# Chunked delta-rule attention: the residual product in two f16 parts of A, the first inverse level by a block transposition, and a new order of the loop

## What was changed

- The product A x1 is made of two products of 16-bit operands: a_h (A rounded to f16) and a_l (the rest, in f16), each against x1, which is now stored in bf16. Before, it was one f32 product per head. GpSimd makes a_l in a new subtraction over 128x1024 elements.
- Level 0 has no matmuls. GpSimd's masked tt_cur is turned over by one VectorE transposition of the tile (128x1024 f16, in blocks), which writes t_cur; t_cur has two buffers.
- The order of the calls in the loops of TensorE, ScalarE, VectorE and GpSimd is changed. The second half of the new outputs, turn_x and keep_y move one iteration later. The products of pair 3 of unit n+1 are stored before level 5 instead of after it. GpSimd's difference and low_part of unit n-1 follow the work on a_h, tt_cur and a_l of unit n.

```diff
--- before.py
+++ after.py
@@ -116,10 +116,11 @@
     kq_t = sb("kq_t", [P, B, HP, 2 * P])
     aq = sb("aq", [P, B, H, 2 * P])
     a_h = sb("a_h", [P, 2, H, P], F16)
-    t_cur = sb("t_cur", [P, H, P], F16)
+    a_l = sb("a_l", [P, 2, H, P], F16)
+    t_cur = sb("t_cur", [P, 2, H, P], F16)
     tt_cur = sb("tt_cur", [P, 2, H, P], F16)
     p_cur = sb("p_cur", [P, N_TT, H, P], F16)
-    x1 = sb("x1", [P, H, D])
+    x1 = sb("x1", [P, H, D], BF16)
     d1 = sb("d1", [P, H, D])
     resid = sb("resid", [P, H, D])
     resid_hl = sb("resid_hl", [P, 2, H, D], BF16)
@@ -128,7 +129,6 @@
     y_tile = sb("y_tile", [P, DM])
     y_sq = sb("y_sq", [P, DM])
     x_t = sb("x_t", [P, KD, P])
-    ident_h = sb("ident_h", [P, P], F16)
     newt = ctx.enter_context(nc.psum_tensor("newt", [P, 2, 512], F32))
     newtt = ctx.enter_context(nc.psum_tensor("newtt", [P, 512], F32))
     front_ps = ctx.enter_context(nc.psum_tensor("front_ps", [P, 2, 512], F32))
@@ -159,6 +159,8 @@
     s_g_ps = sem("s_g_ps")
     s_aq = sem("s_aq")
     s_ah = sem("s_ah")
+    s_al = sem("s_al")
+    s_first = sem("s_first")
     s_tt0 = sem("s_tt0")
     s_p_ps = [sem("s_p_ps0"), sem("s_p_ps1")]
     s_t_ps = [sem("s_t_ps0"), sem("s_t_ps1")]
@@ -254,7 +256,7 @@
                 return
             pool.wait_ge(s_krn, n + 1)
             if n == 0:
-                pool.wait_ge(s_setup, 3)
+                pool.wait_ge(s_setup, 2)
             wait(pool, s_t3_ps, 4 * n - 4)
             pool.tensor_tensor(k_pad[:, n % 2, :, 0:D], k_raw[:, n % B],
                                norms[:, 6, :].unsqueeze(2).to_broadcast([P, H, D]), ALU.mult).then_inc(s_kpad, 1)
@@ -269,9 +271,16 @@
             if not there(n):
                 return
             pool.wait_ge(s_aq, 4 * n + 4)
-            wait(pool, s_p_ps[1], LEVELS * (n - 1))
+            wait(pool, s_ax_ps, n - 1)
             pool.tensor_tensor(a_h[:, n % 2], aq[:, n % B, :, 0:P], ident.unsqueeze(1).to_broadcast([P, H, P]),
                                ALU.subtract).then_inc(s_ah, 1)
+
+        def low_a(n):
+
+            if not there(n):
+                return
+            pool.wait_ge(s_ah, n + 1)
+            pool.tensor_tensor(a_l[:, n % 2], aq[:, n % B, :, 0:P], a_h[:, n % 2], ALU.subtract).then_inc(s_al, 1)
 
         def first_tt(n):
 
@@ -300,11 +309,12 @@
         for n in range(-3, NP + 3):
             if n == -1:
                 pool.memset(x_all[:, :, :], 0.0).then_inc(s_clear, 1)
-            difference(n - 2)
-            low_part(n - 2)
             scale_k(n + 1)
             half_a(n)
             first_tt(n)
+            low_a(n)
+            difference(n - 1)
+            low_part(n - 1)
 
     @block.tensor
     def _(pe):
@@ -344,33 +354,23 @@
         def newton_p(n, level):
             if not there(n):
                 return
-            if level == 0:
-                pe.wait_ge(s_ah, n + 1)
+            if level == 1:
+                pe.wait_ge(s_first, n + 1)
             for hf in range(2):
-                if level == 1:
-                    pe.wait_ge(s_p[hf], LEVELS * n + 1)
-                elif level:
+                if level > 1:
                     pe.wait_ge(s_t[hf], N_T * n + level - 1)
                 for j in range(4):
                     h = 4 * hf + j
-                    if level == 0:
-                        mm = pe.matmul(newt[:, hf, j * P:(j + 1) * P], a_h[:, n % 2, h], ident_h[:, :],
-                                       start=True, stop=True)
-                    else:
-                        mm = pe.matmul(newt[:, hf, j * HB:(j + 1) * HB], a_h[:, n % 2, h],
-                                       even_blocks(t_cur[:, h:h + 1], level), start=True, stop=True)
+                    mm = pe.matmul(newt[:, hf, j * HB:(j + 1) * HB], a_h[:, n % 2, h],
+                                   even_blocks(t_cur[:, n % 2, h:h + 1], level), start=True, stop=True)
                 mm.then_inc(s_p_ps[hf], 1)
 
         def newton_t(n, level):
             if not there(n):
                 return
-            if level == 1:
-                pe.wait_ge(s_tt0, n + 1)
-                wait(pe, s_tt, N_TT * n)
-            else:
-                pe.wait_ge(s_tt, N_TT * n + level - 1)
+            wait(pe, s_tt, N_TT * n + level - 1)
             for hf in range(2):
-                pe.wait_ge(s_p[hf], LEVELS * n + level + 1)
+                pe.wait_ge(s_p[hf], N_TT * n + level)
                 if level < LEVELS - 1:
                     for j in range(4):
                         h = 4 * hf + j
@@ -407,9 +407,13 @@
             if not there(n):
                 return
             pe.wait_ge(s_x1, n + 1)
+            if hf == 0:
+                pe.wait_ge(s_al, n + 1)
             for h in range(4 * hf, 4 * hf + 4):
-                mm = pe.matmul(back_ps[:, 1, h * D:(h + 1) * D], aq[:, n % B, h, 0:P], x1[:, h],
-                               start=(h == 0), stop=(h == H - 1), skip_group_check=True)
+                for part, a_part in enumerate((a_h, a_l)):
+                    mm = pe.matmul(back_ps[:, 1, h * D:(h + 1) * D], a_part[:, n % 2, h], x1[:, h],
+                                   start=(h == 0 and part == 0), stop=(h == H - 1 and part == 1),
+                                   skip_group_check=True)
             if hf == 1:
                 mm.then_inc(s_ax_ps, 1)
 
@@ -471,40 +475,39 @@
                                start=(kd == 0), stop=(kd == KD - 1))
             mm.then_inc(s_lg_ps, 1)
 
-        pe.wait_ge(s_setup, 3)
+        pe.wait_ge(s_setup, 2)
         for n in range(-3, NP + 3):
-            newton_p(n, 0)
             turn(n + 1, 1)
+            new_outputs(n - 2, 1)
             solve(n - 1)
-            route(n - 2)
             newton_p(n, 1)
             products(n + 1, 1)
+            apply_a(n - 1, 0)
             newton_t(n, 1)
-            apply_a(n - 1, 0)
+            apply_a(n - 1, 1)
+            turn_x(n - 2)
             newton_p(n, 2)
-            apply_a(n - 1, 1)
+            turn(n + 1, 2)
             newton_t(n, 2)
-            turn(n + 1, 2)
+            route(n - 2)
             newton_p(n, 3)
             products(n + 1, 2)
             newton_t(n, 3)
+            turn(n + 1, 3)
+            newton_p(n, 4)
+            correct(n - 1)
+            products(n + 1, 3)
+            newton_t(n, 4)
             old_outputs(n - 1)
-            newton_p(n, 4)
-            turn(n + 1, 3)
-            correct(n - 1)
-            newton_t(n, 4)
-            products(n + 1, 3)
             newton_p(n, 5)
+            turn(n + 2, 0)
             update(n - 1)
             newton_t(n, 5)
-            new_outputs(n - 1, 0)
-            turn(n + 2, 0)
-            new_outputs(n - 1, 1)
+            products(n + 2, 0)
             newton_p(n, 6)
             start_values(n)
-            products(n + 2, 0)
             newton_t(n, 6)
-            turn_x(n - 1)
+            new_outputs(n - 1, 0)
 
     @block.scalar
     def _(act):
@@ -541,7 +544,7 @@
             if level < LEVELS - 1:
                 for hf in range(2):
                     act.wait_ge(s_t_ps[hf], N_T * n + level)
-                    act.copy(even_blocks(t_cur[:, HALF[hf]], level), blocks_of(newt[:, hf, 0:4 * HB], level))\
+                    act.copy(even_blocks(t_cur[:, n % 2, HALF[hf]], level), blocks_of(newt[:, hf, 0:4 * HB], level))\
                        .then_inc(s_t[hf], 1)
 
         def newton_tt(n, level):
@@ -598,35 +601,34 @@
             act.copy(logits[:, n, :], y_ps[:, KD * P:KD * P + E]).then_inc(s_lg, 1)
 
         for n in range(-3, NP + 3):
-            keep_xt(n - 2)
-            store_turned(n + 1, 1)
             keep_x1(n - 1)
+            keep_y(n - 2)
             newton_t(n, 1)
             newton_tt(n, 1)
-            keep_logits(n - 2)
-            square_k(n + 3)
+            keep_xt(n - 2)
+            store_turned(n + 1, 2)
             newton_t(n, 2)
-            store_turned(n + 1, 2)
             newton_tt(n, 2)
             high_part(n - 1)
+            keep_logits(n - 2)
             newton_t(n, 3)
             newton_tt(n, 3)
             store_turned(n + 1, 3)
             newton_t(n, 4)
+            square_k(n + 3)
+            newton_tt(n, 4)
+            store_turned(n + 2, 0)
+            newton_t(n, 5)
+            newton_tt(n, 5)
+            square_y(n - 2)
+            newton_tt(n, 6)
             root(n + 3)
-            newton_tt(n, 4)
-            newton_t(n, 5)
-            square_y(n - 2)
-            store_turned(n + 2, 0)
-            newton_tt(n, 5)
-            keep_y(n - 1)
             high_rhs(n)
-            newton_tt(n, 6)
+            store_turned(n + 2, 1)
 
     @block.vector
     def _(dve):
         dve.wait_ge(s_const, 16)
-        dve.tensor_copy(ident_h[:, :], ident).then_inc(s_setup, 1)
         dve.wait_ge(s_small, 32)
         dve.tensor_tensor_reduce(out=y_sq[0:E, :], in0=emb_rows[:, :], in1=emb_rows[:, :], scale=1.0, scalar=0.0,
```

(41 more changed lines are left out.)

## What the kernel has to compute

```python
k_n = k / (np.linalg.norm(k, axis=-1, keepdims=True) + 1e-06)
state = np.zeros((B, H, D, D), dtype=np.float32)
for t in range(S):
    kt, vt, bt = (k_n[:, :, t], v[:, :, t], beta[:, :, t, None])
    y[:, :, t] = np.einsum('bhd,bhde->bhe', q[:, :, t], state)
    v_old = np.einsum('bhde,bhd->bhe', state, kt)
    state = state + bt[:, :, :, None] * np.einsum('bhd,bhe->bhde', kt, vt - v_old)
...
x = _moe_ref(x=x, **moe_kwargs)
return _moe2_ref(x=x, **moe2_kwargs)
```

## The kernel as it stood

| what | us |
|---|---|
| time, median of 3 runs (1283.66 to 1286.22) | 1286.08 |
| the profiled execution, own time | 1288.43 |
| its span | 1286.6 |
| stretch 200 to 400 us of the span: TensorE busy | 199.48 |
| same stretch: VectorE busy | 150.54 |
| same stretch: ScalarE busy | 134.59 |
| same stretch: GpSimd busy | 96.73 |

### Its profile

The page is one execution under the profiler, slowest core; times in us unless marked ns, Lnnn a source line. Parts: engine busy times, 40 slices in busy tenths (PEclk is TensorE's granted clock), DMA queues, the critical chain, the costliest instruction groups (busy, mean ns, idle before and its releaser), DMA issues. The chain is left out here.

```text
span 1286.6 us, 25287 instructions
## 1 busy us (share of the span) xinstructions
PE 1178.4 (92%) x10342; PEld 1018.4 (79%) x10342; DVE 526.6 (41%) x1176; ACT 442.4 (34%) x1035; POOL 305.4 (24%) x238
## 2 busy tenths in 40 slices
PE   1799999999999940999999999969999999999998
PEld 0588888888889830788888888848999999999997
DVE  5677777777777430011111111114343433343332
ACT  1466666666666510100111110003233333333322
POOL 4354444445445216354100000013010100000000
PEclk9999999999999855999999999988999999999999
DMA  8211122222220008799999999922010100000000
GB/s 277 37 38 30 31 38 39 39 39 39 39 39 3 2 13 332 268 394 382 352 328 321 330 325 327 326 90 68 1 49 2 49 1 25 0 24 0 25 1 25
DMA packets 137334, 152.66 MB, mean 119 GB/s; under 512 B 78296, under 2 KB 121248, under 8 KB 136992
## 3 DMA queue, kind: packets, MB, share of 16 engines
q1 hardware_dynamic: 127952, 129.61, 31.2%
q0 software_dynamic: 4832, 15.73, 3.6%
q10 hardware_dynamic: 4464, 6.10, 1.3%
HBM read 129.79 MB, written 21.63 MB: 118 GB/s over the span
## 5 line engine op out<-in xcount | busy, mean ns | idle before, releaser
L1225 PE MATMUL mlp_ps<-xg_t,win 128*128 128x512 f32 x864 | 215.8, 396 | 1.4 <-DVE xg_t L1298 1.4
L1236 PE MATMUL mlp_ps<-wout,sq_hl 128*128 128x384 f32 x1152 | 215.4, 336 | 0.0
L1236 PEld LDWEIGHTS mlp_ps<-wout,sq_hl 128*128 128x128 f32 x1152 | 204.2, 188 | 7.3
L1225 PEld LDWEIGHTS mlp_ps<-xg_t,win 128*128 128x128 f32 x864 | 161.2, 189 | 32.1 <-DVE xg_t L1298 1.8
L1067 PEld LDWEIGHTS expert_ps<-xs_t,w_sb 128*128 128x128 f32 x1488 | 172.5, 193 | 8.9 <-ACT xs_t L1094 1.0
L1067 PE MATMUL expert_ps<-xs_t,w_sb 128*128 128x128 f32 x1488 | 172.8, 277 | 0.6 <-ACT xs_t L1094 0.6
L1078 PE MATMUL expert_ps<-w_sb,ht_sb 128*128 128x384 f32 x496 | 165.1, 486 | 0.0
L696 DVE TENSOR_TENSOR p_cur<-newt,cst 128x256 f16<-128x256 f32 x288 | 108.9, 418 | 83.8 <-PE newt L360 83.8
L1078 PEld LDWEIGHTS expert_ps<-w_sb,ht_sb 128*128 128x128 f32 x496 | 91.8, 190 | 57.5
L1305 DVE TENSOR_TENSOR sq<-relu 128x512 f32<-128x512 f32 x96 | 66.7, 695 | 160.0 <-ACT relu L1263 158.8
L1263 ACT ACTIVATE relu<-mlp_ps 128x512 f32<-128x512 f32 x96 | 57.5, 599 | 170.7 <-PE mlp_ps L1225 170.4
(11 more groups left out here) (147 smaller groups left out, 1601.9 us busy)
## 6 DMA issues: line engine op xcount, KB each, us to landing
w_sb<-in_moe_w SPq DMA_DIRECT2D x62, 1536.0 KB, 8.8
xs<-sorted_x SPq DMA_DIRECT2D x31, 192.0 KB, 7.3
sorted_y<-ys ACTq DMA_DIRECT2D x31, 192.0 KB, 6.2
k_raw<-in_k SPq DMA_DIRECT2D x24, 192.0 KB, 2.8
q_pad<-in_q SPq DMA_DIRECT2D x24, 192.0 KB, 3.8
v_raw<-in_v SPq DMA_DIRECT2D x24, 192.0 KB, 3.7
out<-o_sb SPq DMA_DIRECT2D x6, 768.0 KB, 3.5
sorted_x<-x_all SPq DMA_DIRECT2D x1, 3072.0 KB, 15.9
```

Of the source, the lines that this page charges most:

```text
L1225: mm = pe.matmul(ps[:, 4 + f % 2, :], win[:, a, kd, f * P:(f + 1) * P], xg_t[:, par, b, kd], start=(kd == 0 and a + b == 0), stop=(kd == K ...
L1236: mm = pe.matmul(ps[:, t, 0:DM], sq_hl[:, f % RING, a, t * P:(t + 1) * P], wout[:, b, f], start=(f == 0 and a + b == 0), stop=(f == K2 - 1 ...
```

## Timing with the edit

Faster: a run takes 2.9% less time than it did.

The changed kernel takes 1251.03 us, the median of 4 runs (1248.92 to 1251.91), against 1286.15 us for the kernel before in the same comparison. The ratio is 0.9714, with a 95% interval of 0.9694 to 0.9734. The profiled execution took 1251.91 us itself, with a span of 1250.1 us, 36.5 us shorter than before.

The account below looks back on a forecast made before the run. The prediction took TensorE as the bound: 1.86 us less per iteration, a quarter lost to waits, leaves 1.4 us, 34 us in all; with 3 us of longer tail, 1286 - 34 + 3 = 1255. It predicted 1254 us, range 1239 to 1274.

Parts of the forecast that it names:

- TensorE as the bound: Attention loop, 200 to 400 us: TensorE's matmuls fill 199.48 us at full clock, while VectorE has 150.54 us.
- the price of A x1: TensorE, each iteration: the f32 product's 1.82 us goes and sixteen products of 16-bit operands, 0.41 us, come in.
- A quarter lost to waits: TensorE between the levels: waits for VectorE and ScalarE take a quarter of 1.86 us, leaving 1.4 us per iteration.
- the sum: TensorE's work per iteration: 0.45 us of level 0 plus 1.82 of f32 A x1 less 0.41 added, 1.86 us saved.
- Level 0 on VectorE: Level 0 leaves TensorE, saving 0.45 us per iteration; VectorE loses 1.29 us and gets a transposition of about 1.1 us.
- GpSimd's ring: GpSimd's chain from last products stored through a_l to the store: 11.9 us plus semaphores, below TensorE's 15.0, so no bound.
- The way to slower: GpSimd's a_l ahead of the difference delays VectorE's residual and level 2 by 2.4 us per iteration: 1302 us; slower, chance 0.05.
- The tail: End of the kernel: outputs that move an iteration later lengthen it by some 3 us.
- its 34: Steady iterations: 1.4 us gained in each after the quarter lost to waits, 34 us in all.

## Review

### Why the prediction was right, and what it did not see

The prediction was 1254 us (1239 to 1274); the changed kernel took 1251.03 us, against 1286.15 before.

**The main cause.** The loop of the attention is bound by TensorE, and the f32 product A x1 took 1.81 us of each iteration; as sixteen products of 16-bit operands it takes 0.42 us. With A x1 put back in f32 and everything else of the change kept, the kernel took 1288.24 us (ratio to the kernel before 1.000) and the iteration 16.88 us instead of 15.48. So without this product nothing of the gain is left. It pays only because another part of the change moved VectorE's norm chain of k, six short instructions, from ahead of the masking of level 2 to behind it. With that chain alone put back, the changed kernel took 1293.21 us. With both new parts and none of the reordering it took 1326.61 us, 3% slower than before.

**TensorE as the bound, and the price of A x1: right.** The prediction took 0.41 us for the new product, from the correction's sixteen matmuls, and 1.41 us of saving. Measured were 0.42 us, and 1.40 us per iteration between the changed kernel and the same kernel with A x1 in f32. The Trainium skill, in "TensorE: Matmul & The Clock Gate", section "Wait — 56ns, not 53.3ns?", says that matmuls never start less than about 25 ns apart, however small they are. The trace agrees: 0.42 us for sixteen is 26 ns each.

**A quarter lost to waits: the waits are there, their size is luck.** The prediction took a quarter of the gain away for waits, a round figure with no row behind it. Of 1.86 us expected to go from TensorE, 1.34 went from the iteration (16.82 to 15.48), so 0.52 were missing. TensorE now idles 0.68 us per iteration, where it idled 0.04, and two waits for VectorE, 0.24 and 0.41 us, make up nearly all of it. (Its busy time fell by 1.98 us, 0.12 more than the sum had.) The prediction read this as "less filler between the levels", which holds, but which operation to move is not read off a wait: with the residual moved from ahead of the masking of level 2 to behind it the wait of 0.24 us stayed, and the kernel took 1253.99 us.

**Level 0 on VectorE: counted as a gain of 0.45 us, but no run shows one.** In the old order, with nothing changed but the transposition, the iteration took 16.90 us and the kernel 1297.01 us against 1288.21. There a_h, the masked tt_cur and the transposition (1.25 us, estimated at 1.1) stand end to end ahead of level 1, and TensorE waits in the place of the matmuls that went. In the new order the last products are stored one level earlier. With A x1 in f32 the new order and the transposition together come out even with the kernel before (16.88 against 16.82 us): TensorE's busy time per iteration fell from 16.78 to 16.23 us, and its idle time rose from 0.04 to 0.65. So the terms of the sum do not add as the prediction added them. What level 0 frees is spent on the new waits, and what is left is nearly the gain of A x1. No run has the new order with level 0 still on TensorE, so what the transposition is worth there stays open.

**GpSimd's ring: rightly put aside.** The prediction found room on GpSimd for a_l, which took 2.14 us. With a_l left out of the changed kernel, and the product taken with a_h twice, the iteration took the same 15.48 us and the kernel 1251.86 us.

**The way to slower: the right place, half the cause.** The prediction feared that a_l would hold up the difference and the residual, and with them level 2. Level 2 is indeed where the time can go, but the delay does not come through the residual. In the old order VectorE's norm chain stands ahead of the masking of level 2. The f32 product had stood between the matmuls of level 2 and their use and covered that. With the two 16-bit parts of A as the only change it was short, and TensorE waited 1.53 us there. By the rows this alone would have taken the gain away and left the kernel no slower than before. Two things made it slower. a_l does push the difference back, onto the chain: the chain's first instruction, 0.20 us before, took 0.80 us and ended with the difference, and at full clock an iteration took 17.36 us instead of 16.82 (that the one makes the other is read from the traces; no run separates it). And in most iterations the matmuls behind the wait ran at half clock (1.2 GHz) for about 3.3 us, which brought the iteration to 18.77 us and the kernel to 1324.63 us.

The prediction priced the change as operations removed, and took the list of moved calls as neutral: that step would have failed for the same operations in the old order, by 76 us (1326.61 against 1251.03). With the norm chain alone moved behind level 2 in that old-order kernel it took 1278.62 us, so this one call accounts for 2.49 of the 3.29 us per iteration between the two orders, 1.41 of them by the clock.

**The tail: counted as 3 us longer, and it is not longer.** From the last solve to the routing the kernel took 22.92 us before and 22.79 after. The prediction's time is as near as it is because two errors meet: the steady iterations gained some 3 us less than its 34, and the ends of the attention, which it had at a loss of 3 us, gained. The first a_h starts 3.1 us earlier; in the runs it starts at 36.2 to 36.5 us with the new order and at 39.3 to 39.7 with the old one, so this is the order's. And the stretch from the last a_h to the last solve is 5.0 us shorter. There the kernel before had about 10 us at half clock, with half of A x1 at 1.72 us instead of 0.91, and the changed kernel kept the full clock. Half clock over 10 us would lose 5 us (an estimate); that it is the reason is read from the traces, and no run separates it.

### What to carry to other kernels

A product that is made cheaper takes away the filler that other engines' work was hidden behind. Before counting its time as gained, look for what is issued right behind it, which engine must deliver that, and what stands ahead of it in that engine's queue; work that nobody waits for (here the norms of two units later) belongs behind the operation that is waited for. An operation moved onto another engine can also delay that engine's next one into a moment where it holds up a third. Price a change and its reordering together, and test them apart: here the same operations gave 1326.6 us in one order and 1251.0 in the other.

### What the runs showed of the hardware

- Behind a wait of about 1.5 us the clock fell in most iterations and not in all. With 1.53 us of TensorE idle ahead of level 2, the matmuls of the next 3.3 us had twice their spacing, the granted clock over 200 us was 0.91 of full, and the iteration took 18.77 us; four earlier iterations of the same run with 1.54 us of idle kept the full clock and took 17.36. So the half clock cost 1.41 us per iteration. With waits of 0.95 and 0.44 us, seven of eleven iterations ran at full clock (16.83 us) and four did not (17.41 to 19.13). With 0.24 and 0.41 us the clock was 1.00 from 200 to 400 us. Why equal waits end differently no run shows.
- A VectorE instruction on 8 elements per partition (TENSOR_SCALAR, f32, SBUF to SBUF) took 0.16 us alone, but 0.80 us when its turn came during a GpSimd subtraction, and ended with it (208.93 and 208.90 us); with the chain put back in the changed kernel it was 0.71 us (214.99 and 214.96). The Trainium skill, in "SBUF — State Buffer", section "Who interferes with whom", says that tensor_scalar can enter a mode that takes the port pair shared with GpSimd, and that the later of the two then blocks fully. Both traces agree.
- VectorE's block transposition of 1,024 f16 elements per partition took 1.24 us, beside 2.14 us for a GpSimd instruction over as many elements.
